# Keys turned by VectorE and moved through device memory instead of turned by TensorE, with row statistics on ScalarE and GpSimd, in a fused attention and MLP kernel on one core

### What does this kernel compute?

```python
def _attn_ref(q, k, v, alpha):
    B, H, S, D = q.shape
    state = np.zeros((B, H, D, D), dtype=np.float32)
    y = np.zeros_like(q)
    for t in range(S):
        state = alpha[:, :, t, :, None] * state + np.einsum('bhd,bhe->bhde', k[:, :, t], v[:, :, t])
        y[:, :, t] = np.einsum('bhd,bhde->bhe', q[:, :, t], state)
    return y

def _moe_ref(x, w_in, conv_w, w_out):
    h = np.maximum(x @ w_in, 0.0)
    ...
    for k in range(K):
        conv_out += conv_w[k][None, None, :] * hp[:, k:k + S, :]
    gate = 1.0 / (1.0 + np.exp(-conv_out))
    return h * gate @ w_out

def _moe2_ref(x, g_ln, w_ch1, w_ch2):
    mu = np.mean(x, axis=-1, keepdims=True)
    var = np.mean((x - mu) ** 2, axis=-1, keepdims=True)
    xn = (x - mu) / np.sqrt(var + 1e-06) * g_ln
    ch = np.maximum(xn @ w_ch1, 0.0) @ w_ch2
    return x + ch
```

### What does the change do?

- For chunks from number 6 on, "kt" is no longer a part of TensorE and ScalarE. VectorE turns the scaled keys in blocks of 32 by 32 into the `decay` tile of the chunk, one DMA sends them to `key_blocks` in device memory, and four DMAs fetch them into `k_row` with the blocks in their places. The update waits for these. The "kt" items stand earlier in the plan, and the outputs and updates of Bc and Cc later. The five earlier chunks with an update go as before.
- The rows go through device memory too: one DMA out, four in, in the place of 16 between tiles. The turning of the rows stands after step 5 of the second MLP, not after step 1.
- Mean and variance of the rows: two passes of ScalarE with accumulation (sum, then squares less the mean) and small operations on GpSimd replace `bn_stats`, `bn_aggr` and an addition on VectorE.
- The ends of the decays: one VectorE operation with broadcasts instead of two; for chunks 3 and 4 it stands later.
- ScalarE issues the stores of a window from step 2 of the next window, not at its end.
- One mean and its centring, and the loads of six pieces of weights, move from the lead-in to the first MLP of window 0.

```diff
@@ -61,19 +61,19 @@
     NPIECE = len(pieces)
     number = {(name, t, first): i for i, (name, t, first, m, src) in enumerate(pieces)}
     IN, OUT, CH1, CH2 = range(0, 6), range(6, 10), range(10, 16), range(16, 22)
-    BEFORE_MLP = 2
...
         plan += [("sc", 2), ("kt", 2), ("mean", CH1[0])] + inverses(3, 2, 3) + [("qk", 3), ("border", 0)]
         plan += several("piece", OUT[1:3]) + several("stage", CH1[3:5])
-        plan += [("out", 2), ("upd", 2), ("centre", CH1[0]), ("state", 2), ("x", 2)]
-
-        plan += [("sc", 3), ("kt", 3), ("a", 4), ("mean", CH1[1]), ("piece", OUT[3]), ("piece", CH2[0])]
-        plan += [("out", 3), ("upd", 3), ("x", 3), ("centre", CH1[1]), ("state", 3), ("piece", CH1[0])]
-        plan += [("stage", CH1[5])] + several("stage", CH2[1:6])
+        plan += [("out", 2), ("upd", 2), ("centre", CH1[0]), ("state", 2), ("x", 2), ("ends", 3)]
+
+        plan += [("sc", 3), ("kt", 3), ("a", 4), ("piece", OUT[3]), ("piece", CH2[0])]
+        plan += [("out", 3), ("upd", 3), ("x", 3), ("state", 3), ("ends", 4), ("piece", CH1[0])]
         return plan
 
     def with_pieces(plan):
 
-        beside = {("hid", 3): [("mean", CH1[2])],
-                  ("hid", 4): [("centre", CH1[2]), ("mean", CH1[3])],
+        beside = {("hid", 0): several("stage", [CH1[5], CH2[1]]),
+                  ("hid", 1): [("stage", CH2[2])],
+                  ("hid", 2): [("mean", CH1[1]), ("stage", CH2[3])],
+                  ("hid", 3): [("centre", CH1[1]), ("mean", CH1[2]), ("stage", CH2[4])],
+                  ("hid", 4): [("centre", CH1[2]), ("mean", CH1[3]), ("stage", CH2[5])],
                   ("hid", 5): [("centre", CH1[3]), ("mean", CH1[4])],
                   ("hid", 6): [("centre", CH1[4]), ("mean", CH1[5])],
                   ("gate", 7): [("centre", CH1[5])],
@@ -121,6 +123,8 @@
         A, Bc, Cc, An = AHEAD + 1 + 3 * g, AHEAD + 2 + 3 * g, AHEAD + 3 + 3 * g, AHEAD + 4 + 3 * g
         mlp = []
...
         for f in range(FT1 + LAG):
+            if g > 0 and f == 2:
+                mlp += [("store", j) for j in range(TPW)]
             stages = []
             if f < FT1:
                 stages.append(("hid", f))
...
         mlp += [("cx", c) for c in range(CT)]
-        mlp += [("z", 0), ("yt", 0), ("z", 1)] + [("turn", c) for c in range(CT)] + [("z", 2)]
+        mlp += [("z", 0), ("yt", 0), ("z", 1), ("z", 2)]
         for f in range(LAG, FT2 + LAG):
             mlp.append(("proj2", f - LAG))
             if f < FT2:
                 mlp.append(("z", f))
+            if f == 5:
+                mlp += [("turn", c) for c in range(CT)]
             if f == LAG + 7:
+                mlp += [("sum", j) for j in range(TPW)]
+            if f == LAG + 8:
                 mlp += [("stat", j) for j in range(TPW)]
         mlp += [("res", j) for j in range(TPW)]
+        if An < NCHUNK:
+            mlp.append(("kt", An))
 
         def inverses(n):
             return [("inv", (n, i)) for i in range(NI)]
 
-        beside = {("gate", LAG - 1): [("kt", A)],
-                  ("proj", FT1 - LAG): [("a", Bc)],
+        beside = {("proj", FT1 - LAG): [("a", Bc)],
                   ("proj", FT1 - 2): [("sc", A)],
                   ("cx", CT - 1): [("out", A), ("upd", A)] + inverses(Bc)[:2],
                   ("z", 0): [("state", A), ("x", A)],
                   ("z", 1): inverses(Bc)[2:],
-                  ("z", 2): [("qk", Bc)],
+                  ("z", 2): [("qk", Bc), ("kt", Bc)],
                   ("proj2", 1): [("a", Cc)],
-                  ("proj2", 2): [("sc", Bc), ("kt", Bc)] + inverses(Cc),
-                  ("proj2", 3): [("out", Bc), ("upd", Bc), ("state", Bc), ("x", Bc)],
-                  ("z", 6): [("qk", Cc)],
+                  ("proj2", 2): [("sc", Bc)] + inverses(Cc),
+                  ("proj2", 4): [("out", Bc), ("upd", Bc), ("state", Bc), ("x", Bc)],
+                  ("z", 6): [("qk", Cc), ("kt", Cc)],
                   ("proj2", 5): [("a", An)],
-                  ("proj2", 6): [("sc", Cc), ("kt", Cc)] + inverses(An),
-                  ("proj2", 7): [("out", Cc), ("upd", Cc), ("state", Cc), ("x", Cc)],
+                  ("proj2", 6): [("sc", Cc)] + inverses(An),
+                  ("proj2", 9): [("out", Cc), ("upd", Cc), ("state", Cc), ("x", Cc)],
                   ("z", 11): [("qk", An)]}
         if g == 0:
             beside = {("cx", CT - 1): [("qk_turn", A)] + inverses(A)[:1],
@@ -169,11 +178,11 @@
                       ("proj2", 3): [("sc", Bc), ("kt", Bc)],
                       ("z", 6): inverses(Cc),
                       ("proj2", 4): [("out", Bc), ("upd", Bc), ("state", Bc), ("x", Bc)],
-                      ("z", 7): [("qk", Cc)],
+                      ("z", 7): [("qk", Cc), ("kt", Cc)],
                       ("z", 8): [("a", An)],
-                      ("proj2", 6): [("sc", Cc), ("kt", Cc)],
+                      ("proj2", 6): [("sc", Cc)],
                       ("z", 9): inverses(An),
-                      ("proj2", 7): [("out", Cc), ("upd", Cc), ("state", Cc), ("x", Cc)],
+                      ("proj2", 9): [("out", Cc), ("upd", Cc), ("state", Cc), ("x", Cc)],
...
+        row_blocks = nc.dram_tensor("row_blocks", [P, TPW * C], F32, kind="Internal").ap()
+        key_blocks = nc.dram_tensor("key_blocks", [P, NP * P], F32, kind="Internal").ap()
...
+        KT_EARLY = updates_before(EARLY)
+
+        def copies_before(n):
+
+            return min(updates_before(n), KT_EARLY)
+
+        def moves_before(n):
+
+            return 16 * NQ * max(updates_before(n) - KT_EARLY, 0)
...
-            def move_rows(g):
+            def send_keys(n):
+
+                if n >= EARLY and has_update(n):
+                    m = updates_before(n) - KT_EARLY
+                    sp.wait_ge(keys_turned, m + 1)
+                    sp.wait_ge(krow_moved, 16 * NQ * m)
+                    sp.dma_start(key_blocks[:, :], decay[n % 2][:, :]).then_inc(keys_out, 16)
+
+            def fetch_keys(n):
+
+                if n >= EARLY and has_update(n):
+                    m = updates_before(n) - KT_EARLY
+                    sp.wait_ge(u_done, updates_before(n))
+                    sp.wait_ge(keys_out, 16 * (m + 1))
+                    for i in range(NQ):
+                        held = key_blocks.rearrange("(j t) (p i c) -> i t p j c", j=NQ, i=NQ, c=Q)[i]
+                        to = k_row[i * Q:(i + 1) * Q, :].rearrange("t (p j c) -> t p j c", p=NP, j=NQ)
+                        sp.dma_start(to, held).then_inc(krow_moved, 16)
+
+            def send_rows(g):
 
                 sp.wait_ge(blocks_turned, (g + 1) * CT)
+                sp.wait_ge(rows_moved, 16 * NQ * g)
+                sp.dma_start(row_blocks, turned.rearrange("p j c q -> p (j c q)")).then_inc(rows_out, 16)
+
+            def fetch_rows(g):
+
+                sp.wait_ge(rows_out, 16 * (g + 1))
                 sp.wait_ge(stored, 16 * rows(g, 0))
                 for i in range(NQ):
-                    for j in range(NQ):
-                        held = turned[j * Q:(j + 1) * Q, :, :, i * Q:(i + 1) * Q]
-                        to = xrows[i * Q:(i + 1) * Q, :, :].rearrange("p j (c q) -> p j c q", c=CT)[:, :, :, j * Q:(j + 1) * Q]
-                        sp.dma_start(to, held).then_inc(rows_moved, 16)
+                    held = row_blocks.rearrange("(j q) (t i x) -> i q t j x", j=NQ, i=NQ, x=Q)[i]
+                    to = xrows[i * Q:(i + 1) * Q, :, :].rearrange("p t c -> p (t c)").rearrange("p (t j x) -> p t j x", j=NQ, x=Q)
+                    sp.dma_start(to, held).then_inc(rows_moved, 16)
...
             for n in range(AHEAD + 2, NCHUNK):
+                g, u = divmod(n - AHEAD - 2, NCH // NW)
                 if n + 1 < NCHUNK:
                     load_decays(n + 1)
+                if u == 1:
+                    fetch_rows(g)
                 load_values(n)
-                if n == AHEAD + 3:
-                    move_rows(0)
-                elif n > AHEAD + 3 and n % (NCH // NW) == (AHEAD + 2) % (NCH // NW):
-                    move_rows((n - AHEAD - 2) // (NCH // NW))
+                send_keys(n)
                 if n + 1 < NCHUNK:
                     load_keys(n + 1)
-            move_rows(NWIN - 1)
+                fetch_keys(n)
+                if u == 0:
+                    send_rows(g)
+            fetch_rows(NWIN - 2)
+            send_rows(NWIN - 1)
+            fetch_rows(NWIN - 1)
...
+                    elif what == "sum":
+
+                        pool.wait_ge(sums_done, rows(g, n + 1))
+                        nc.gpsimd.tensor_scalar(less_mean[:, n:n + 1], total[:, n:n + 1], -1.0 / C, None, ALU.mult).then_inc(mean_known, 1)
                     elif what == "stat":
 
+                        pool.wait_ge(squares_done, rows(g, n + 1))
+                        nc.gpsimd.tensor_scalar(rstd[:, n:n + 1], squares[:, n:n + 1], 1.0 / C, LN_EPS, ALU.mult, ALU.add).then_inc(var_done, 1)
                         pool.wait_ge(var_done, rows(g, n + 1))
```

(109 more changed lines are left out.)

### What did one profiled run look like?

How to read it: one execution, slowest core, us unless ns; L and a number is a source line. 1 busy time by engine, 2 the same in 40 slices (tenths; PEclk the granted TensorE clock), 3 DMA queues, 4 the chain that set the end, 5 groups by cost and what they waited for, 6 DMA issues and landing times.

```text
span 639.0 us, 12779 instructions
## 1 busy us (share of the span) xinstructions
PE 626.4 (98%) x5077; PEld 599.7 (94%) x5077; DVE 528.0 (83%) x989; ACT 228.5 (36%) x452; POOL 83.0 (13%) x111
## 2 busy tenths in 40 slices
PE   7999999999999999999999999999999999999998
PEld 6789998999999999999999999999999999999897
DVE  7999899899978998889988899889998899149513
ACT  2554533264223432244321542235322443225310
POOL 1850344200001000100001000010001000010001
PEclk9999999999999999999999999999999999999999
DMA  9970223611253014420262112630144201110021
GB/s 230 310 208 11 44 56 80 149 35 39 44 155 100 2 39 102 110 87 13 47 152 71 56 38 37 164 98 2 38 94 118 87 1 28 24 37 2 8 30 38
DMA packets 123253, 47.65 MB, mean 75 GB/s; under 512 B 86815, under 2 KB 122426, under 8 KB 123194
## 3 DMA queue, kind: packets, MB, share of 16 engines
q1 hardware_dynamic: 113712, 34.23, 24.2%
q10 hardware_dynamic: 9482, 12.60, 5.7%
HBM read 37.37 MB, written 4.72 MB: 66 GB/s over the span
## 4 chain that ended last, share of the span: by engine, by line
PE 80%; DVE 14%; issue 2%; ACT 2%; DMA 1%; ACTq 0%; SPq 0%; DVEq 0%
PE bank L1005 9%; PE bank L1006 8%; PE bank L1011 8%; PE bank L1039 7%; PE bank L1034 7%; PE bank L1035 7%; DVE cv L766 4%; PE bank L985 4%; PE bank L878 4%; PE bank L990 4%; PE bank L986 4%; PE bank L910 3%; PE bank L966 3%; PE bank L960 3%; PE bank L961 3%
## 5 line engine op out<-in xcount | busy, mean ns | idle before, releaser
L620 ACT ACTIVATE g_hi<-bank 128x384 fp32r<-128x384 f32 x96 | 47.6, 496 | 172.1 <-PE bank L1011 172.1
L1005 PE MATMUL bank<-x_hi,w_ch_hi 128*128 128x384 f32 x288 | 100.3, 348 | 0.6 <-ACT x_hi L612 0.6
L1006 PE MATMUL bank<-x_hi,w_ch_lo 128*128 128x384 f32 x288 | 96.4, 335 | 0.0
L766 DVE SCALAR_TENSOR_TENSOR cv<-h,small_t,cv 128x384 f32<-128x384 f32 x128 | 78.3, 615 | 19.6 <-ACT cv L604 13.0
L801 DVE SCALAR_TENSOR_TENSOR g_lo<-bank,g_hi 128x384 fp32r<-128x384 f32 x96 | 51.9, 543 | 46.0 <-ACT g_hi L620 45.9
L1034 PE MATMUL bank<-w_ch_hi,g_hi 128*128 128x384 f32 x264 | 88.3, 334 | 0.0
L1035 PE MATMUL bank<-w_ch_lo,g_hi 128*128 128x384 f32 x264 | 88.2, 334 | 0.0
L539 POOL TENSOR_SCALAR_AFFINE_SELECT sc<-sc 128x512 f32<-128x512 f32 x48 | 31.4, 679 | 372.5 <-ACT sc L580 372.5
L727 DVE RECIPROCAL k_main<-decay 128x128 f32<-128x128 f32 x88 | 75.6, 910 | 0.3 <-PE bank L895 0.3
L985 PE MATMUL bank<-g_hi,w_out_hi 128*128 128x384 f32 x192 | 66.9, 349 | 1.7 <-DVE g_hi L777 1.2
L1011 PE MATMUL bank<-x_lo,w_ch_hi 128*128 128x384 f32 x288 | 65.5, 334 | 0.0
(11 more groups left out here) (119 smaller groups left out, 1139.3 us busy)
## 6 DMA issues: line engine op xcount, KB each, us to landing
a_in<-in_alpha_dram SPq DMA_DIRECT2D x74, 96.0 KB, 2.3
q_in<-in_q_dram SPq DMA_DIRECT2D x72, 96.0 KB, 2.5
k_in<-in_k_dram SPq DMA_DIRECT2D x72, 96.0 KB, 2.5
loaded<-in_moe_w_ch_dram ACTq DMA_DIRECT2D x12, 384.0 KB, 5.8
scratch<-scratch SPq DMA_DIRECT2D x128, 36.0 KB, 2.0
out_dram<-scratch ACTq DMA_DIRECT2D x24, 192.0 KB, 2.6
v_in<-in_v_dram SPq DMA_DIRECT2D x22, 192.0 KB, 2.7
loaded<-in_moe_w_in_dram ACTq DMA_DIRECT2D x6, 256.0 KB, 4.8
```

Source lines behind the costliest of these rows:

```text
L766: nc.vector.scalar_tensor_tensor(out=cv[:, n % LAG, :], in0=h[:, tiles1(g, n) % NH, w + tap:w + tap + W], scalar=taps[:, tap, n:n + 1], in ...
L1005: pe.matmul(dst, hi[:, wcols], x2_hi[:, c, :], start=c == 0, stop=False)
L1006: pe.matmul(dst, lo[:, wcols], x2_hi[:, c, :], start=False, stop=False)
```

### What were the times without the change?

| | before |
|---|---|
| time, median of 3 (us) | 640.86 (639.91 to 641.17) |
| profiled execution, time / span (us) | 640.92 / 639.0 |
| TensorE (PE) busy | 626.4 us, 98% |
| VectorE (DVE) busy | 528.0 us, 83% |
| ScalarE (ACT) busy | 228.5 us, 36% |
| GpSimd (POOL) busy | 83.0 us, 13% |
| granted TensorE clock | 1.00 in all slices |
| DMA, mean over the span | 75 GB/s |

### Faster or slower?

Faster: a run takes 0.88% less time than it did.

| | before | after |
|---|---|---|
| time, median (us) | 640.69 | 634.58 (634.39 to 636.28) |
| profiled execution, time / span (us) | 640.92 / 639.0 | 634.52 / 632.8 |
| TensorE busy (us) | 626.4 | 617.7 |
| VectorE busy (us) | 528.0 | 509.2 |
| ScalarE busy (us) | 228.5 | 248.1 |

The ratio is 0.9912 with a 95% interval of 0.9899 to 0.9926, so the change takes 5.6 us off, with 4.7 to 6.5 as the bounds; the medians differ by 6.1 us. It is faster as forecast, but it gains about 60% of the 9.6 us of the sum. The ratio times the 640.86 us of before gives 635.2 us, just above the range; the plain median after, 634.58 us, is just inside it. So the size of the gain is what has to be explained, and not the edge of the range.

A forecast was written before the change was run, and what follows sets the result against it. TensorE was taken to bound the kernel, busy 69.9 of 70 us in steady windows. 640.9 less 15 x 0.64 = 9.6 us of key transposes gave 631.3 us, 8 in 10 between 629.3 and 635.0.

The forecast's parts named there:

- the 9.6 us of the sum: TensorE's key transposes of 15 chunks from number 6 on: 15 x 0.64 us, all taken off the kernel's time.
- a price of 0.64 us each: TensorE time for one chunk's four key transposes, from three sets taking 1.91 us in a 70 us window.
- All on the path: TensorE, busy 69.9 of 70 us in steady windows: what is taken there shortens the kernel one for one, 9.6 us.
- The later stores: Stores issued later, counted together with the lead-in: nothing to half a microsecond gained.
- VectorE and the new routes keep up: VectorE gains 16.4 us, loses 13.2, 4.4 and probably some 8; a few microseconds of key send and fetch should hide.
- the strongest way to the other side: Keys late at the update in 15 chunks, held in SyncE's queue: 1 us each gives about 646 us; slower 0.05.
- The lead-in: Ends and one centring leave VectorE while TensorE sometimes waits: with the later stores, nothing to half a microsecond.

### Why was the prediction right in direction and wrong in size?

**The main cause.** TensorE is busy nearly all the time before and after, and it lost 3.5 us of key transposes from its path, 1.3 us at the starts of six windows, where ScalarE's stores no longer come first, and perhaps 0.7 us in the lead-in. The first of these is what had been taken for 9.6 us. The prediction gave 15 sets of four TensorE transposes a price of 0.64 us each, 9.6 us, and called all of it path. That term failed twice: the price was too high, and 6 of the 15 sets were not on the path. The kernel became 5.6 us faster by the ratio (0.9899 to 0.9926), 6.1 by the medians. The 0.64 us was busy time, and the record of a short product reaches over the start of what follows. By the starts in the two traces, a set between two other products costs 0.39 us: from the first score product of a chunk to the second product of z (the first product of the second MLP) it is 1.76 us with the set and 1.38 us without. That holds for 9 of the 15 sets, 3.5 us. With the late transposes simply left out of the kernel before it became 2.4 us faster (1.5 to 3.3), not 9.6; with them done twice it became 4.5 us slower, not 9.6.

The Trainium skill, in "Perfetto Trace Analysis", section "Identifying the Most-Contended Engine", warns that the busy share of matmuls is not a good measure of how close a kernel is to its roofline, because pipelined instructions look smaller in the trace. The busy time misled here too, but the other way round: the set is drawn 0.66 us long, and the next product starts 0.42 us after its start. The Trainium skill, in "TensorE: Matmul & The Clock Gate", section "Step-by-step: what each phase is for", gives a mechanism, that the drain of one matmul overlaps the fill of the next; the 109 ns between the starts of transposes that are each drawn 272 ns long fit it, though the profile models the ends of matmuls and no run here shows fill and drain apart.

**"All on the path."** The prediction took every set as time that TensorE would get back. That failed for the other 6 sets, those of the first chunk of a window. They stood between hid and proj, the two products of the first MLP, and proj needs VectorE's first g_hi. With the transposes left out, that product started 1.22 us behind the last group of hid, as before, and waited 0.53 us for g_hi. A second set at the same place added 0.13 us only. So these transposes filled a wait, and taking them away gave nothing by itself. The list of waits of the kernel before does not show this wait in windows 1 to 6, since other work fills it. What shows it is that the next consumer's other input arrives as the filler ends. In the kernel before, VectorE's cast of g_hi ends at 357.34, and the proj starts at 357.40:

```profile
356.98 0.36 DVE L777 CAST g_hi<-cv 128x384 fp32r<-128x384 f32 x1
```

**The later stores.** The prediction gave them and the lead-in together nothing to half a microsecond, and put nothing into its sum. That was too little. Before the change ScalarE issued three stores, 1.39 us, behind a wait for the residual rows and ahead of the first copy of the new window, and that copy begins the chain to g_hi. With the stores alone issued at step 2 of the next window, the kernel became 1.6 us faster by the medians (1.3 to 2.5 by the ratio); its trace shows 0.22 to 0.23 us less from hid to proj, on average over six windows. It is the second largest part of the gain, on an engine that was busy only 36% of the time.

**VectorE and the new routes keep up.** This step held. The forecast was that VectorE comes out a little lighter, by 9.2 us when its terms are added up; it went from 528.0 to 509.2 us, 18.8 us lighter. The turn of the keys took 0.71 us each and not 1.09, the ends fell by 10.7 us and not by some 8, and an addition of 3.7 us in the statistics went too. With the transposes gone, the stores and the lead-in as in the change, but the old ways of rows and statistics and no new way of keys, the kernel took 635.07 us, against 634.58 of the whole change. The keys do not come early everywhere, though. For one chunk of the kernel after, SyncE's issues and, below the dots, TensorE's update:

```profile
312.40 0.34 SPq L493 DMA_DIRECT2D key_blocks<-decay  x1
312.83 1.88 SPq L454 DMA_DIRECT2D q_in<-in_q_dram  x4
314.76 1.85 SPq L454 DMA_DIRECT2D k_in<-in_k_dram  x4
316.71 2.61 SPq L504 DMA_DIRECT2D k_row<-key_blocks  x4
...
322.78 0.67 PE L1027 MATMUL bank<-v_in,k_row 128*64 128x48 f32 x16
```

SyncE issues eight loads between the send and the fetch of the keys, so the last of the four fetches is issued from 318.69 to 319.32. With the median 2.7 us from the start of an issue to landing, the keys are there at about 321.4 by my estimate; the landing in the trace is at 321.46, and the update starts at 322.78. In the 15 chunks of this trace the keys landed between 0.6 and 18 us ahead of their update. So the strongest way to the other side that the prediction named, keys held up in SyncE's queue, did not come about in any of them, but at the closest it was 0.6 us away.

**The lead-in.** The forecast for it and the stores together was up to half a microsecond. With the lead-in part alone the kernel before became 0.7 us faster (0.1 to 1.2). Its share in the trace after, 1.2 us up to the first proj of window 0, cannot be trusted: kernels whose lead-in was not changed reached that point between 0.7 us earlier and 1.1 us later than the kernel before in their profiled executions. How much of it is the shorter ends, the moved mean or chance stays open: the wait of 1.2 us for VectorE that the later ends were to remove was still there, at 1.7 us, with the lead-in part alone.

**The sum again.** 9 x 0.39 = 3.5 us for the sets ahead of the second MLP's products, 6 x 0.22 = 1.3 us for the later stores, and 0.7 us from the lead-in make 5.5 us, inside the 4.7 to 6.5 us that the ratio allows. The first two terms are read from starts in the traces, the third from run times with bounds of 0.1 and 1.2, so the sum agrees with the measurement but is no sharp test of it.

### What carries over to other kernels?

Price short TensorE work by the start of its neighbour behind less its own start, in the timeline, and not by the length or busy time of its records: here 0.42 us against 0.66, and its removal gave 0.39. Before counting a removed piece as path, look at when the next consumer's other inputs arrive, for a piece may fill a wait that no list of waits shows. And look at the little-used engines where a stage begins: a wait and a few DMA issues ahead of the first copy of a stage can matter: here later stores gave 1.3 us, as much as three of the nine sets.

### What did the runs show of the hardware?

- In the kernel after, a VectorE block turn of a whole 128x512 tile took 708 ns on average with dense rows on both sides (`decay<-k_main`), while the turns that gather and spread blocks took 1092 to 1126 ns for the same number of elements (`decay<-a_in`, `decay<-k_in`, `q_hat<-q_in`).
- One broadcast operation of 8 elements a partition took 271 ns on average where two of 4 had taken 404 ns of record each, 17.2 us in all before and 6.5 after. The medians are 167 and 229 ns: single long records raise both averages.
- In the first microseconds, transposes of the same form started 0.213 us apart in the profiled execution before and 0.109 us apart in the one after, at a granted clock of 1.00 in both profiles (two stretches of the timelines, before and then after):

```profile
7.11 0.42 PE L861 MATMUL bank<-ident,q_in 128*128 128x128 f32 x1
7.33 0.42 PE L862 MATMUL bank<-ident,k_in 128*128 128x128 f32 x1
```

```profile
6.99 0.27 PE L950 MATMUL bank<-ident,q_in 128*128 128x128 f32 x1
7.10 0.27 PE L951 MATMUL bank<-ident,k_in 128*128 128x128 f32 x1
```

  This part of the plan is the same in both kernels. Of the eight kernels' profiles six had 0.21 us there, among them one with the lead-in of the change, and two had 0.109. It is one source of the unsteady lead-in; what sets it was not tried.
